# Attention: halves of the value blocks added by GpSimd from the third pair on, and the angle weights loaded at once behind all pairs

## The edit

From the third pair on GpSimd adds the first 16 values of each block of 32 to the last 16 (`halve_values`, 128x384), between `windows` and `spread_key_max` of the pair, and VectorE sums the 16 results. The load of the next transposed values waits for that addition. The angle weights are one load of 128x2048 into a buffer of their own, issued behind all loads of the pairs. ScalarE and GpSimd round and subtract them in four pieces of 128x512, two behind each of the last two pairs. Semaphore counts are adapted to four pieces, also where they are left out here.

```diff
--- before.py
+++ after.py
@@ -78,8 +78,7 @@
 TOK_BANKS = (BANKS_A, BANKS_B, BANKS_A, BANKS_B, BANKS_A, BANKS_B, BANKS_A)
 TOK_INTO = ((0, 4, 1), (0, 1, 1), (2, 3, 1), (1, 4, 1), (1, 4, 2), (1, 2, 1), (2, 4, 1))
 N_TOK = len(TOK_INTO)
-W_ATT = KD * DM // 8
-JOBS_ATT, JOBS_IN, JOBS_SG, JOBS_OUT = 8, 8, 8, 4
+JOBS_ATT, JOBS_IN, JOBS_SG, JOBS_OUT = 4, 8, 8, 4
 J_IN = JOBS_ATT
 J_SG = J_IN + JOBS_IN
 J_OUT = J_SG + JOBS_SG
@@ -156,6 +155,8 @@
         den = at("den", 173952, QTILES)
         rden = at("rden", 174016, QTILES)
         kmax = [at(f"kmax{s}", 174080 + 96 * s, NBLK) for s in range(2)]
+        vhalf = [at(f"vhalf{s}", 174272 + 1536 * s, S // 2) for s in range(2)]
+        wtw = at("wtw", 69632, KD * DM)
         kt = [at(f"kt{s}", 196608 + 3200 * s, KPAD) for s in range(2)]
 
         wch = at("wch", 36864, KD * DM, F32R)
@@ -202,7 +203,9 @@
         kmax_found = sem("kmax_found")
         kmax_done = sem("kmax_done")
         windows_done = sem("windows_done")
+        vhalf_made = sem("vhalf_made")
         vsum_made = sem("vsum_made")
+        w_att_in = sem("w_att_in")
         vmean_done = sem("vmean_done")
         scores_done = sem("scores_done")
         masked_done = sem("masked_done")
@@ -316,7 +319,7 @@
         def pieces(stage, n):
 
             if stage == "att":
-                return [(wth, wtl, n * W_ATT, W_ATT, 0)]
+                return [(wth, wtl, n * DM, DM, n * DM)]
             hi, low, cols = {"in_u": (wuh, wul, DM), "in_v": (wvh, wvl, DM), "sg": (wsh, wsl, 576), "out": (woh, wol, DM)}[stage]
             return [(hi, low, n * cols, cols, 0)]
 
@@ -324,7 +327,7 @@
 
         def staged(stage, s):
 
-            return raw_in[s] if stage in ("in_u", "in_v") else raw[s]
+            return wtw if stage == "att" else raw_in[s] if stage in ("in_u", "in_v") else raw[s]
 
         def z_part(t, h):
             return t[:, h * Z_HALF:(h + 1) * Z_HALF]
@@ -433,7 +436,6 @@
             sp.wait_ge(vsum_made, 1)
             load_vt((2, 0, 1))
             load_v(1)
-            load_w(w_att, 0, 0, 0, W_ATT)
 
             def step(pair, more, more2):
                 i, s, _ = pair
@@ -442,7 +444,10 @@
                     sp.wait_ge(kmax_done, i + 2)
                     sp.wait_ge(windows_done, i + 2)
                     load_k((i + 3, 1 - s, None))
-                    sp.wait_ge(vsum_made, i + 2)
+                    if i < 1:
+                        sp.wait_ge(vsum_made, i + 2)
+                    else:
+                        sp.wait_ge(vhalf_made, i)
                     load_vt((i + 3, 1 - s, None))
                 if more2:
                     if i >= 2:
@@ -451,15 +456,15 @@
                 if more3:
                     sp.wait_ge(scores_done, i * 2 + 4)
                     load_q((i + 3, 1 - s, None))
-                if more:
-                    load_w(w_att, i + 1, i + 1, 1 - s, W_ATT)
 
             over_pairs(sp, step)
+            load(wtw[:, :], w_att, 0, w_att_in)
 
             load(t2[:, :], w_tokr, 0, wr0_in)
             load(t3[:, :], w_tokr, 1, wr1_in)
 
             sp.wait_ge(windows_done, PAIRS)
+            sp.wait_ge(kmax_done, PAIRS)
             load(wi1[:, :], w_toki, 1, wi1_in)
             sp.wait_ge(w_lo, JOBS_ATT)
             load(t4[:, :], w_toki, 0, wi0_in)
@@ -533,6 +538,16 @@
                                  vmean[s][0:NBLK, :].unsqueeze(1).broadcast_to([NBLK, QTILES, 2 * DV])
                                  ).then_inc(vmean_spread, 1)
 
+            def halve_values(pair):
+
+                i, s, m = pair
+                pool.wait_ge(vt_in[s], m * 16 + 16)
+                if i >= 4:
+                    pool.wait_ge(vsum_made, i - 1)
+                v = vt[s][:, :].rearrange("p (n two w) -> p n two w", two=2, w=BLOCK // 2)
+                pool.tensor_tensor(vhalf[s][:, :].rearrange("p (n w) -> p n w", w=BLOCK // 2),
+                                   v[:, :, 0, :], v[:, :, 1, :], ALU.add).then_inc(vhalf_made, 1)
+
             for s in range(2):
                 pool.memset(vmean[s][:, :], 1.0).then_inc(const_set, 1)
             pool.memset(consts[:, 0:1], float(np.float32(np.pi / 2))).then_inc(const_set, 1)
@@ -547,10 +562,13 @@
                 i, s, m = pair
                 if more2:
                     windows((i + 2, s, m + 1))
+                    halve_values((i + 2, s, m + 1))
                     spread_key_max((i + 2, s, m + 1))
                 if more:
                     spread_vmean(after(pair))
-                lo("att", i, i, s)
+                if i >= PAIRS - 2:
+                    for n in range(2 * (i - PAIRS + 2), 2 * (i - PAIRS + 2) + 2):
+                        lo("att", n, n, s)
 
             over_pairs(pool, pair_step)
 
@@ -666,12 +684,10 @@
                 act.activation(by_k(resid[:, :])[:, :, ds(t * P, P)], by_k(ps[:, s, :]), ACT.Copy
                                ).then_inc(resid_done, 1)
 
-            def hi(stage, n, job, s, m):
-
-                act.wait_ge(w_loaded[s], m * 16 + 16)
-                for high, _, first, cols, at_raw in pieces(stage, n):
-                    last = act.activation(high[:, ds(first, cols)], raw[s][:, at_raw:at_raw + cols], ACT.Copy)
-                last.then_inc(angle_w_hi, 1)
+            def angle_w(n):
+
+                act.wait_ge(w_att_in, 16)
+                act.activation(rows(wth, n, DM), rows(wtw, n, DM), ACT.Copy).then_inc(angle_w_hi, 1)
 
             act.preload_act_table(ACT.Exp)
             exps((0, 0, 0), 0, 0)
@@ -690,7 +706,9 @@
                 evacuate_turned(pair, 1)
                 if more:
                     exps(after(pair), 0, 1)
-                hi("att", i, i, pair[1], pair[2])
+                if i >= PAIRS - 2:
+                    for n in range(2 * (i - PAIRS + 2), 2 * (i - PAIRS + 2) + 2):
+                        angle_w(n)
 
             over_pairs(act, pair_step)
             x_turned(0, 0)
@@ -719,6 +737,7 @@
                     act.activation(rows(zh, n - 3, DM), rows(zr, n - 3, DM), ACT.Copy).then_inc(zrh_done, 1)
                 if n == 0:
                     act.wait_ge(wr0_in, 16)
+                    act.wait_ge(w_lo, JOBS_ATT)
                     for h in range(2):
                         tok_w(w0h, t2, h)
                 if 9 <= n < 13:
...
@@ -860,10 +879,14 @@
             def sum_values(pair):
 
                 i, s, m = pair
-                dve.wait_ge(vt_in[s], m * 16 + 16)
-                if i >= 2:
+                if i < 2:
+                    dve.wait_ge(vt_in[s], m * 16 + 16)
+                    parts, width = vt[s], BLOCK
+                else:
+                    dve.wait_ge(vhalf_made, i - 1)
                     dve.wait_ge(scores_done, i * 2 - 2)
-                dve.tensor_reduce(vsum[s][:, :], vt[s][:, :].rearrange("p (n w) -> p n w", w=BLOCK),
+                    parts, width = vhalf[s], BLOCK // 2
+                dve.tensor_reduce(vsum[s][:, :], parts[:, :].rearrange("p (n w) -> p n w", w=width),
                                   AX.X, ALU.add).then_inc(vsum_made, 1)
 
             def masked(pair, h):
...
```

More of the change, by code:

```diff
@@ L785, in in_hi @@
             def in_hi(n):
-                act.wait_ge(w_loaded[n % 2], (J_IN + n) // 2 * 16 + 16)
+                act.wait_ge(w_loaded[n % 2], n // 2 * 16 + 16)
                 act.activation(rows(wuh if n < KD else wvh, n % KD, DM), raw_in[n % 2][:, :], ACT.Copy
@@ L1069, in _ @@
                 for j in range(2):
-                    hi("sg", c * 2 + j, None, j, c + J_SG // 2)
+                    hi("sg", c * 2 + j, None, j, c + (J_SG - J_IN) // 2)
             for b in range(B):
@@ L1105, in _ @@
                     if c == 0:
-                        hi("out", k, J_OUT + k, k % 2, (J_OUT + k) // 2)
+                        hi("out", k, J_OUT + k, k % 2, (J_OUT - J_IN + k) // 2)
                 dve.wait_ge(sg_used, (c + 1) * KD)
@@ L1395 @@
         "v_t": channels_first(v),
-        "w_att": weight_pieces(moe_w_theta, KD, JOBS_ATT),
+        "w_att": weight_pieces(moe_w_theta, KD, 1),
         "w_tokr": np.concatenate([weight_pieces(r_halves[n], TPB, 1) for n in range(2)], axis=0),
```

## The program it belongs to

```python
def _attn_ref(q, k, v) -> np.ndarray:
    B, H, S, D = q.shape
    block, window = (32, 16)
    nb = S // block
    scale = 1.0 / np.sqrt(D)
    k_sum = k.reshape(B, H, nb, block, D).max(axis=3)
    v_sum = v.reshape(B, H, nb, block, D).mean(axis=3)
    scores_l = scale * np.matmul(q, k.transpose(0, 1, 3, 2))
    pos = np.arange(S)
    mask_l = np.abs(pos[:, None] - pos[None, :]) < window
    scores_s = scale * np.einsum('bhsd,bhnd->bhsn', q, k_sum)
    scores_s = scores_s + np.log(block)
    scores_l_m = np.where(mask_l, scores_l, -1000000000.0)
    scores_all = np.concatenate([scores_l_m, scores_s], axis=-1)
    scores_all = scores_all - np.max(scores_all, axis=-1, keepdims=True)
    a = np.exp(scores_all)
    a = a / (np.sum(a, axis=-1, keepdims=True) + 1e-09)
    v_all = np.concatenate([v, v_sum], axis=2)
    return np.matmul(a, v_all).astype(np.float32)

def _moe_ref(x, w_theta, w_tok_r, w_tok_i, w_ch) -> np.ndarray:
    theta = x @ w_theta
    cos_t, sin_t = (np.cos(theta), np.sin(theta))
    zr = x * cos_t
    zi = x * sin_t
    yr = np.einsum('ts,bsd->btd', w_tok_r, zr)
    yi = np.einsum('ts,bsd->btd', w_tok_i, zi)
    y = yr + yi
    u = x + y
    return (u + np.maximum(u @ w_ch, 0.0)).astype(np.float32)

def _moe2_ref(x, w_in, g_ln, w_sg, b_sg, w_out) -> np.ndarray:
    h = x @ w_in
    c = np.float32(np.sqrt(2.0 / np.pi))
    h = 0.5 * h * (1.0 + np.tanh(c * (h + 0.044715 * h ** 3)))
    d_ff = h.shape[-1]
    u, v = (h[..., :d_ff // 2], h[..., d_ff // 2:])
    mu = np.mean(v, axis=-1, keepdims=True)
    var = np.mean((v - mu) ** 2, axis=-1, keepdims=True)
    v_n = (v - mu) / np.sqrt(var + 1e-06) * g_ln
    v_s = np.einsum('ts,bsd->btd', w_sg, v_n) + b_sg[None, :, None]
    gated = u * v_s
    return (x + gated @ w_out).astype(np.float32)

def reference(**kwargs):
    ...
    attn_out = _attn_ref(**attn_kwargs)
    B, H, S, D = attn_out.shape
    x = np.ascontiguousarray(attn_out.transpose(0, 2, 1, 3)).reshape(B, S, H * D)
    x = _moe_ref(x=x, **moe_kwargs)
    return _moe2_ref(x=x, **moe2_kwargs)
```

## The kernel as it stood

| | before |
|---|---|
| median of 3 | 373.31 us (373.03 to 373.4) |
| the profiled execution, its own time | 373.2 us |
| its span in the profile | 371.4 us |
| TensorE busy | 350.9 us, 94% |
| VectorE busy | 220.6 us, 59% |
| ScalarE busy | 165.1 us, 44% |
| GpSimd busy | 177.5 us, 48% |

### Profiler output for the unedited kernel

The page is one execution under the profiler, slowest core; times in us unless marked ns, Lnnn a source line. Parts: engine busy times, 40 slices in busy tenths (PEclk is TensorE's granted clock), DMA queues, the critical chain, the costliest instruction groups (busy, mean ns, idle before and its releaser), DMA issues.

```text
span 371.4 us, 6442 instructions
## 1 busy us (share of the span) xinstructions
PE 350.9 (94%) x2532; PEld 310.3 (84%) x2532; DVE 220.6 (59%) x460; ACT 165.1 (44%) x277; POOL 177.5 (48%) x114
## 2 busy tenths in 40 slices
PE   5678779999999999999999999999999999999996
PEld 2556667878899999999988888888888999998885
DVE  3889977899779999997522220201265944324222
ACT  1789997899954315461253324122175302011000
POOL 2476734898858000532549968530053875233000
PEclk9899999999999999999999999999999999999999
DMA  7999967000000000300201321330000020001222
GB/s 270 414 401 406 364 229 302 0 1 2 1 2 0 2 0 0 115 0 8 93 0 58 88 88 39 101 110 2 0 0 2 0 58 0 0 0 58 85 104 94
DMA packets 11691, 32.45 MB, mean 87 GB/s; under 512 B 1424, under 2 KB 2704, under 8 KB 11024
## 3 DMA queue, kind: packets, MB, share of 16 engines
q1 hardware_dynamic: 11664, 32.07, 24.0%
HBM read 28.92 MB, written 3.15 MB: 86 GB/s over the span
## 4 chain that ended last, share of the span: by engine, by line
PE 63%; DVE 18%; ACT 9%; issue 5%; DMA 4%; SPq 0%; POOL 0%; DVEq 0%; ACTq 0%
PE ps L1125 51%; PE ps L1266 4%; PE ps L1267 3%; PE ps L1268 3%; DVE probs L875 2%; DMA kt<-k_t 2%; DVE resid L1002 2%; DVE y L991 2%; ACT probs L651 2%; DVE zr L986 1%; DMA vt<-v_t 1%; DVE vsum L866 1%; DVE zl L991 1%; ACT zi L708 1%; ACT ps L712 1%
## 5 line engine op out<-in xcount | busy, mean ns | idle before, releaser
L651 ACT ACTIVATE probs<-probs,negmax 128x120 f32<-128x120 f32 x96 | 30.4, 383 | 9.9 <-DVE negmax L875 9.9
L631 POOL TENSOR_TENSOR vnl<-vraw,vnh x12 | 16.9, 1443 | 34.3 <-ACT vnh L822 34.3
L1125 PE MATMUL ps<-wsh,vnl 128*128 128x384 f32 (+1 forms) x96 | 32.1, 334 | 0.0
L1125 PE MATMUL ps<-wsh,vnh 128*128 128x384 f32 (+1 forms) x96 | 32.1, 334 | 0.0
L1125 PE MATMUL ps<-wsl,vnh 128*128 128x384 f32 (+1 forms) x96 | 32.1, 334 | 0.0
L1002 DVE TENSOR_TENSOR resid<-resid,ps 128x384 f32<-128x384 f32 (+3 forms) x28 | 25.2, 943 | 6.7 <-PE ps L1268 6.7
L1266 PE MATMUL ps<-w1h,x 128*128 128x384 f32 x72 | 24.1, 335 | 0.6 <-issue 0.6
L1266 PE MATMUL ps<-w0h,zh 128*128 128x384 f32 x72 | 24.2, 337 | 0.4 <-DVE t1l L1008 0.4
L638 POOL TENSOR_TENSOR gl<-gated,gh 128x1536 fp32r<-128x1536 f32 x4 | 14.0, 3498 | 22.2 <-ACT gh L826 22.2
L826 ACT ACTIVATE gh<-gated 128x1536 fp32r<-128x1536 f32 x4 | 6.0, 1491 | 40.0 <-DVE gated L1108 40.0
L1078 DVE BATCH_NORM_STATS2 stats<-vraw 128x6 f32<-128x512 f32 x12 | 8.3, 689 | 25.5 <-ACT vraw L813 25.5
(11 more groups left out here) (155 smaller groups left out, 1108.3 us busy)
## 6 DMA issues: line engine op xcount, KB each, us to landing
vs<-v_win SPq DMA_DIRECT2D x8, 780.0 KB, 8.9
kt<-k_t SPq DMA_DIRECT2D x8, 400.0 KB, 7.6
qs<-q_t SPq DMA_DIRECT2D x8, 384.0 KB, 6.4
vt<-v_t SPq DMA_DIRECT2D x8, 384.0 KB, 6.9
out<-resid SPq DMA_DIRECT2D x12, 256.0 KB, 2.0
t<-w_tokr SPq DMA_DIRECT2D x2, 1152.0 KB, 7.7
raw<-w_sg SPq DMA_DIRECT2D x8, 288.0 KB, 2.9
raw_in<-w_in SPq DMA_DIRECT2D x8, 256.0 KB, 2.7
```

The lines of the kernel that those rows point to most:

```text
L631: pool.tensor_tensor(rows(vnl[b], j, DM), rows(vraw[b], j, DM), rows(vnh[b], j, DM).bitcast(F32), ALU.subtract).then_inc(vnl_done, 1)
L651: last = act.activation(p, p, ACT.Exp, bias=negmax[s][:, j:j + 1], scale=-1.0)
L1125: last = pe.matmul(dst, a, b, start=n == 0, stop=n == len(every) - 1)
```

## Timing with the edit

New time over old: 1.0052, so slower.

The changed kernel is slower. On the first chip it took 376.28 us in the median of 13 executions (373.04 to 378.66) beside 373.47 us before, 2.8 us more. The ratio is 1.0052, with a 95% interval of 1.0038 to 1.0067, or about 1.9 us; it leaves out the longest execution as a slow one. On a second chip it was 1.0068 (1.0037 to 1.0099). The scatter is new as well: the kernel before stays within about 2.5 us on each chip, the changed one spreads over about 5 us. The execution profiled here is among the short ones, 374.76 us with a span of 373.0 us, against a span of 371.4 us before. So its trace explains 1.6 us; the median execution lies another 1.5 us above it.

A forecast was written before the change was run, and what follows sets the result against it. VectorE was taken to bound the pair loop, with ScalarE and the transfers close behind. Terms: -2.7 - 0.2 + 2.05 + 0.3 = -0.55 us, from 373.3 to 372.7 us, range 371.2 to 374.2.

The forecast's parts named there:

- a gain of 2.9 us in the loop over the pairs: Pair loop: VectorE's shorter block sums save 2.7 us over six pairs, the first weight piece out of the way 0.2.
- a loss of 2.35 us from angle weights that are prepared late: End of the stage: 2.05 us more before the first angle matmul, plus about 0.3 us from last exponentials held back.
- the later stages only shift: Stages behind the start of the angles: they should just shift with that start, with no term of their own.
- the first piece of weights out of the way: Pair loop: the first piece of angle weights no longer lies ahead of early keys, put at another 0.2 us gained.
- The two copies of weights behind the seventh pair: Behind the seventh pair: two weight copies hold the last exponentials back, a loss of about 0.3 us.
- The tail in front of the angles: Before the first angle matmul: one copy and two subtractions of 128x512 take 3.2 us instead of 1.16, 2.05 more.
- The forecast's own rival: Pair loop: GpSimd's halving delays scores, VectorE gets half of its 2.7 us, weights cost 2.35: about 374.1 us; slower 0.18.

## Afterwards

### Why the prediction was wrong

The forecast was 372.7 us, 0.6 us faster, as the difference of a gain of 2.9 us in the loop over the pairs and a loss of 2.35 us from angle weights that are prepared late. Measured was a ratio of 1.0052 (1.0038 to 1.0067), about 1.9 us slower (2.8 us between the medians), and 376.28 us lies outside the range of 371.2 to 374.2. The main cause is the move of the angle weights behind the last pairs. Alone it made the kernel 0.66% slower (1.0038 to 1.0093), while GpSimd's additions alone, with the weights as before, came to 0.9954 (0.9928 to 0.9981) on that chip and to 0.9987 (0.9963 to 1.0011) on another. Multiplied, the two parts make 1.0020 or 1.0053. In the shortest executions the two cancel: 373.04 us for the changed kernel, 373.03 for the kernel before. Two steps of the sum failed. The gain in the loop was 2.2 to 2.3 us and not 2.9, which by itself uses up the 0.55 us that were forecast. And there was no term for time that TensorE loses at half clock, 1.57 us in the profiled execution, or stopped.

*The end of the first angle tile carries everything.* In all ten profiled executions of this study, from the moment when TensorE turns the third tile of tokens (right behind the first angle tile) to the end, the time is the same:

| kernel | last turned probabilities copied from, us | third tile turned at, us | between them | span, us | rest |
|---|---|---|---|---|---|
| before | 56.73 | 61.59 | 4.86 | 371.4 | 309.8 |
| changed | 54.81 | 63.21 | 8.40 | 373.0 | 309.8 |
| changed, other chip | 55.73 | 64.12 | 8.39 | 373.9 | 309.8 |
| changed, loads held apart | 55.22 | 62.02 | 6.80 | 371.8 | 309.8 |
| weights moved alone | 57.28 | 64.09 | 6.81 | 373.9 | 309.8 |
| halving alone | 57.66 | 62.50 | 4.84 | 372.3 | 309.8 |
| halving alone, other chip | 58.20 | 63.05 | 4.85 | 372.9 | 309.9 |

(The two runs with extra matmuls and the one with all pieces behind the seventh pair have 309.7 to 309.9 too.) So the prediction's step that the later stages only shift was right to 0.1 us in every trace, and their losses lie ahead of that point.

*The gain in the loop: the right mechanism, 0.6 us too large.* The prediction gave 2.7 us for six sums at 0.46 us each, and 0.2 us for the first piece of weights out of the way. The sum fell from 942 to 541 ns, by 0.40 us, and the period of the loop from 5.74 to 5.33 us. The sum of the fourth pair started 0.26 us earlier (22.62 against 22.88), and with it five sums are shorter: 0.26 + 5 x 0.40 = 2.3 us. The sixth sum, the third pair's, lay where VectorE waited for keys (1.39 us after it, 1.71 before the change), so most of its saving was not seen. The Trainium skill's page "VectorE: DVE Perf Modes", in the section "The perf-mode tier table (the rule you actually need)", gives tensor_reduce only the 1x rate, and in "Specifications" a clock of 0.96 GHz. At one element a cycle an estimate from that page is 384 / 0.96 = 400 ns saved; the trace agrees, with 401.

*The two copies of weights behind the seventh pair: right.* They were to hold the last exponentials back by 0.3 us. The loop was 2.2 to 2.3 us ahead at the seventh pair's second copy of turned probabilities (49.05 against 51.28) and 1.92 us ahead at the eighth's.

*The tail in front of the angles: right.* Priced at 2.05 us for two pieces of 128x512 instead of one of 128x256. From the last copy of turned probabilities to the first angle matmul it took 58.77 - 54.81 = 3.96 us against 58.71 - 56.73 = 1.98, so 1.98 us more. With the clock kept up the column "between" says the same: 6.80 against 4.86.

*What failed most: the sum had work and waits, and no term for TensorE's clock or its code.* By now the balance is -1.92 + 1.98 = +0.06 us: no gain, where the prediction had -0.55 because its gain in the loop was too large. The rest of the profiled loss, 1.57 us, is the first angle tile at half clock: its twelve products took 4.61 us instead of 3.04. TensorE had stood idle for 2.17 us before, a wait that the prediction itself had worked out and priced only as delay. The clock fell behind that wait in two of the four executions profiled with it (8.40 and 8.39 us between, against 6.80 and 6.81), and in neither of the two in which nine matmuls without use filled the gap. With all weights prepared behind the seventh pair TensorE waited 1.74 us at another place, and the clock fell behind that wait too. The Trainium skill's page "TensorE: Matmul & The Clock Gate", in the section "Part 1: The HAM clock gate (the "warmup" mystery)", says that an idle array drops to 1.2 GHz and a busy one gets 2.4 GHz. The trace agrees on the two levels and on the fall behind an idle stretch, with granted clocks of 0.50 at 60 to 62 us. The two executions that kept 1.00 behind the same wait show that a wait of this length does not always bring the fall.

*The second loss, which the prediction also lacked: TensorE stops in the loop, most likely out of code.* In four of the ten profiled executions TensorE stopped for 2.07 to 2.27 us in the pair loop, always between the same two matmuls of the seventh pair's scores, with nothing to wait for, and its clock was at half behind the stop: in the two with nine extra matmuls, in the one with all weights behind the seventh pair, and in one with the halving alone. All four have the halving and so the loop of 5.33 us; of the eight with it three have none and one has a stop of 0.79 us. The two executions without the halving have no stop, but in one of them, with only the weights moved, the 24 matmuls of that group took 1.19 us instead of 0.85 and TensorE hesitated between the same two. The block of code behind that point started to move 0.1 to 0.4 us ahead of the stop in the four, 1.7 us ahead in the one of 0.79 us, and 2.3 to 3.3 us ahead of the same matmul in the five executions without a stop, 2.3 in the one that hesitated (at 41.48 us for a matmul at 44.28 in the kernel before, at 39.80 for one at 42.61 in the changed kernel). In the four TensorE had also hesitated one pair earlier: the 24 matmuls there took 1.23 to 1.58 us instead of 0.84. The stop and the half clock behind it cost 4.1 and 4.2 us in the two executions with nine extra matmuls: from the eighth pair's key maximum to the last copy of turned probabilities it took 18.18 and 18.24 us, against 14.05 in both executions of the changed kernel. With the halving alone the execution with the stop had a span of 372.9 us where the shortest had 370.0: about 2.9 us, more than the whole gain of the halving. The Trainium skill's page "Runtime: NRT & Kernel Launch", in the section "Instruction fetch mechanics", says that code is refilled in 16 KiB blocks of 256 instructions over a DMA queue of the sequencer's own, while it runs the block before. The trace agrees on the size: 19 packets with 0.31 MB on that queue. That the late block is what TensorE waited for is inferred from these times; no run changed the fetch.

*What stays open.* The stop was seen only with the faster loop, but with two traces of the slower one it is not shown that it needs it. Why one block comes 2 us late in some executions is not known: the other transfers took the whole of the DMA engines' time in both kinds, and holding 3.3 MB of weight loads back did not remove it. Of the changed kernel as it is only two executions were profiled, and both have the fall of the clock and no stop. The first is 1.5 us shorter than the median on its chip. The second, 375.73 us, is as long as the median on its chip; beside the fall of the clock it has keys for the fourth pair that came late, which put its loop 0.9 us behind the first. So how the median's loss divides between the fall of the clock (1.6 us when it happens), the stop (3 to 4 us) and late keys was not measured. Half clock in the loop can have a part in it too: with the halving alone the clock was at half for 7 us in the middle of the loop in one execution, behind waits of 1.85 and 0.98 us, and cost 1.5 us. The forecast's own rival, key windows and scores held up by GpSimd's additions, did not happen: in the profiled execution VectorE never waited for the halves, in the one on the second chip once, for 0.63 us ahead of a longer wait for keys, and the halving alone was not slower.

### What to carry to other kernels

When a change leaves TensorE idle for 2 us or so in front of a dense stretch, price the wait and also the dense matmuls behind it at half clock: here 1.57 us on top of 1.98, in two of four executions. Work that is moved from a loop with slack to the end of a stage is paid in full there, in the series of its engines; small pieces inside the loop, where only the last is exposed, were worth the busy time that they took. And read several executions before trusting one: a gain of 2 us in the loop was undone in some executions by a stop that the changed kernel's own two profiles do not show.

### What the runs showed of the hardware

- A wait of 2.16 or 2.17 us on TensorE was followed by the 1.2 GHz level in two executions and not in two others, with the same instructions of TensorE around it. A wait of 1.74 us, and one of 1.85 with another of 0.98 behind it, were followed by it too, in one execution each.
- TensorE's code, 16 KB a block and about one block for each pair, seems to come too late at times in code without branches (inferred from the order of events): stops of 2.07, 2.07, 2.18 and 2.27 us, with the block starting to move 0.1 to 0.4 us ahead of the stop, where executions without a stop have 2.3 to 3.3 us.
- The stop costs more than its length: with the clock at half for 3 to 7 us behind it, 4.1 and 4.2 us for stops of 2.07 and 2.18.
- The other transfers ran at 400 to 420 GB/s and took the whole of the DMA engines' time from 10 to 30 us in all ten traces, and in eight of them to 40 us or longer.
